# The first chunk of a fused convolution and double feed-forward kernel: x by rows, turned and crossed on TensorE, and blocks 0 and 1 interleaved

### What is the reference?

```python
def _attn_ref(x, weight):                      # weight: 8 heads x 7 taps
    w = softmax(weight, axis=-1)               # written out with max, exp, sum + 1e-9
    x_pad = concatenate([zeros(B, 6, D), x])   # causal, per sequence
    # out[s, channel] = sum over k of w[head of channel, k] * x_pad[s + k, channel]

def _moe_ref(x, w_gate, w_val, w_out):
    g = x @ w_gate
    return (g * (1.0 / (1.0 + np.exp(-g))) * (x @ w_val)) @ w_out

def _moe2_ref(x, w_in, w_out):
    h = x @ w_in
    g = np.where(h > 0.0, h, np.exp(np.minimum(h, 0.0)) - 1.0)
    return g @ w_out

def reference(...):
    return _moe2_ref(_moe_ref(_attn_ref(x, weight).reshape(8192, 192), ...), ...)
```

### Which lines change?

For chunk 0 alone, x is loaded by token rows (one load of the tail columns from SyncE's queue, one of all 192 columns from ScalarE's) into two staging buffers; TensorE turns it by eight transposes into two PSUM banks. ScalarE copies the tail into the paired buffer, VectorE mixes MAIN out of PSUM, with the taps in reverse order so that the largest range is written first. CROSSED is made by a matmul of the mixed MAIN with a permutation instead of four DMAs. Blocks 0 and 1 run slot by slot (TWICE, MAIN, CROSSED, each for both blocks). Weight pieces 4 and 5 now wait for the turned x and are made beside blocks 0 and 1. The constants are built in another order, and six of the eight warm-up matmuls stand at the very start.

```diff
-    WARM_BEFORE, WARM_AFTER = 2, 8
+    WARM_BEFORE, WARM_AFTER = 6, 2
+        x_first = stage[:, 4:6, :]...        # [P, 4, 256]
+        CROSS0 = down[1]
+        X_MAIN, X_TAIL = down[2], down[3]
-        BEFORE0 = 4
+        BEFORE0 = 3
-        AHEAD = 6
-        BESIDE0 = {1: 6, 3: 7, 4: 8, 5: 9}
+        AHEAD, READY = 6, 4
+        BESIDE0 = {f: READY + f for f in range(6)}
...
@@ sync
+                elif i >= 4:
+                    sp.wait_ge(first_main, 1)
-            load_x(0, 0)
+            sp.dma_start(x_first[:, :, D:2 * P], x_rows[:, :, P:D]).then_inc(first_loaded, 16)
             for i in range(AHEAD):
                 load_piece(i)
             load_x(1, 1)
-            for i in range(AHEAD, PIECES1 - 1):
+            for i in range(AHEAD, PIECES1):
                 load_piece(i)
-            cross1(0)
-            load_piece(PIECES1 - 1)
@@ gpsimd
+            for apart in (0, P):
+                select(ident[:, :], apart, [[-1, P + TAIL]], 1, ALU.not_equal, 1.0)
...
-            for apart in (0, TAIL, -TAIL):
-                select(fold[:, :], apart, [[-1, P]], 1, ALU.not_equal, 1.0)
+            pool.wait_ge(consts, IDENT)
+            pool.tensor_tensor(fold[:, :], ident[:, 0:P], ident[:, TAIL:TAIL + P], ALU.add).then_inc(consts, 1)
@@ scalar
+            a.dma_start(x_first[:, :, 0:D], x_rows).then_inc(first_loaded, 16)
...
+            a.wait_ge(first_tail, 1)
+            for rows, ahead in ((TOP, 0), (LOW, 1)):
+                nc.scalar.activation(paired[rows, HALO - ahead:HALO - ahead + T], X_TAIL[rows, :], ACT.Copy)\
+                    .then_inc(paired_done, 1)
...
-            input1_hi(0, 0)
-            input1_hi(0, 1)
-            for i in range(BEFORE0, AHEAD):
+            a.wait_ge(mix0_ready, 1)
+            nc.scalar.activation(in_a["hi"][:, TWICE, :], MIX0[:, :], ACT.Copy).then_inc(first_hi, 1)
+            a.wait_ge(mix_step, TAPS)
+            nc.scalar.activation(in_a["hi"][:, MAIN, :], mixed[:, 0, :], ACT.Copy).then_inc(first_hi, 1)
+            a.wait_ge(cross0_ready, 1)
+            nc.scalar.activation(in_a["hi"][:, CROSSED, :], CROSS0[:, :], ACT.Copy).then_inc(first_hi, 1)
+            for i in range(BEFORE0, READY):
                 make_hi(a, i)
@@ vector
-            transpose_x(0, 0)
...
+            v.wait_ge(first_main, 1)
+            for step_of, k in enumerate(reversed(range(TAPS))):
+                late = HALO - k
+                dst, src, tap0 = mixed[:, 0, late:T], X_MAIN[:, 0:T - late], taps[:, 0, k:k + 1]
+                if step_of == 0:
+                    v.wait_ge(tap_step, TAP_STEPS)
+                    v.tensor_scalar(dst, src, tap0, None, ALU.mult).then_inc(mix_step, 1)
+                else:
+                    v.wait_ge(mix_step, step_of)
+                    v.scalar_tensor_tensor(dst, src, tap0, dst, ALU.mult, ALU.add).then_inc(mix_step, 1)
...
+            first_input_lo(TWICE, MIX0[:, :], 1)
+            for part, turned_x in enumerate((X_MAIN, X_TAIL)):
+                v.tensor_copy(halos[:, 1, part, :], turned_x[:, T - HALO:T]).then_inc(mix_step, 1)
+            first_input_lo(MAIN, mixed[:, 0, :], 2)
+            first_input_lo(CROSSED, CROSS0[:, :], 3)
@@ tensor
+            def first_blocks():
+                for made, slot in enumerate((TWICE, MAIN, CROSSED), 1):
+                    for f in (0, 1):
+                        if slot == TWICE:
+                            wait_weights(pe, UP1_AT[f])
+                        pe.wait_ge(first_hi, made)
+                        gate, val = third(gate_bank(f), val_bank(f), up1_w, f, in_a, slot, slot == TWICE,
+                                          slot == CROSSED, lambda: pe.wait_ge(first_lo, made))
...
+                if chunk0:
+                    first_blocks()
+                for f in range(2 if chunk0 else 0, N1):
...
-            pe.wait_ge(consts, CONSTS)
-            warm(WARM_BEFORE)
+            pe.wait_ge(zeroed, 1)
+            warm(WARM_BEFORE, halos[:, :, :, :].rearrange("p a b c -> p (a b c)")[:, 0:P])
+            pe.wait_ge(consts, HEADS_SET)
...
-            warm(WARM_AFTER)
+            pe.wait_ge(first_loaded, 32)
+            for turned_x, c0, turned_sem in ((X_TAIL, P, first_tail), (X_MAIN, 0, first_main)):
+                for a in range(T // P):
+                    last = nc.tensor.transpose(turned_x[:, a * P:(a + 1) * P], x_first[:, a, c0:c0 + P],
+                                               ident[:, 0:P])
+                last.then_inc(turned_sem, 1)
+            warm(WARM_AFTER, ident[:, 0:P])
             pe.wait_ge(zeroed, ZEROED)
-            pe.wait_ge(xt_in, 3)
+            pe.wait_ge(paired_done, 2)
             for k in range(PAIRS):
                 pe.wait_ge(diag_done, k + 1)
                 last = mm(MIX0[:, :], diag[:, k, :], paired[:, 2 * k:2 * k + T], k == 0, k == PAIRS - 1)
             last.then_inc(mix0_ready, 1)
+            pe.wait_ge(mix_step, TAPS)
+            mm(CROSS0[:, :], ident[:, TAIL:TAIL + P], mixed[:, 0, :], True, True).then_inc(cross0_ready, 1)
```

More of the change, by code:

```diff
@@ L61, in mix_ffn_ffn @@
     x_blocks = x.rearrange("b s d -> (b s) d").rearrange("(c n i) d -> c i n d", n=T // B, i=B)
+    x_rows = x.rearrange("b s d -> (b s) d")[0:T, :].rearrange("(a p) d -> p a d", p=P)
     out_blocks = out.rearrange("(c n i) d -> c i n d", n=T // B, i=B)
@@ L85, in mix_ffn_ffn @@
         stage = sb("stage", [P, STAGES, PIECE])
+        ident = sb("ident", [P, P + TAIL])
         fold = sb("fold", [P, P])
@@ L124, in mix_ffn_ffn @@
         result = after_stage[:, 5:7, :]
+        x_first = stage[:, 4:6, :].rearrange("p s c -> p (s c)")[:, 0:T // P * 2 * P]\
+            .rearrange("p (a d) -> p a d", d=2 * P)
         up = [ctx.enter_context(nc.psum_tensor(f"up{i}", [P, T], F32)) for i in range(4)]
@@ L172, in mix_ffn_ffn @@
         mix0_ready = sem("mix0_ready")
+        first_loaded = sem("first_loaded")
+        first_tail = sem("first_tail")
+        first_main = sem("first_main")
+        paired_done = sem("paired_done")
+        cross0_ready = sem("cross0_ready")
+        first_hi = sem("first_hi")
+        first_lo = sem("first_lo")
         piece_hi = sem("piece_hi")
@@ L210, in mix_ffn_ffn @@
         MIX = 2 * TAPS + 2
-        STEPS0 = 1 + TAPS + 3
+        STEPS0 = TAPS + 2
         ZEROED = 5
-        TAIL_AFTER = 2
         TAP_STEPS = 9
-        CONSTS = 2 + 3 + 4
+        IDENT, HEADS_SET, CONSTS = 4, 8, 9
         def mixed_before(c):
@@ L221, in transposed_before @@
         def transposed_before(c):
-            return 2 * c + 1
+            return 2 * (c - 1)
         def turned(m):
@@ L272, in mix_ffn_ffn @@
             out_piece(wo2_rows, out2_w, q, [(D, P, TAIL), (D + TAIL, 0, P)], "dve")
-        AHEAD = 6
-        BESIDE0 = {1: 6, 3: 7, 4: 8, 5: 9}
-        assert AHEAD + len(BESIDE0) == PIECES1 and len(pieces) - PIECES1 <= N1
+        AHEAD, READY = 6, 4
+        BESIDE0 = {f: READY + f for f in range(6)}
+        assert READY + len(BESIDE0) == PIECES1 and len(pieces) - PIECES1 <= N1
         def beside1(f, make):
@@ L324, in load_x @@
             def load_x(c, index):
-                if not is_int(c, 0):
+                if not is_int(c, 1):
                     sp.wait_ge(xt_in, transposed_before(c))
@@ L360, in cross1 @@
             def cross1(c):
-                cross(input1(c), in1_hi, in1_lo, 2 * c + 1, in1_crossed)
+                cross(input1(c), in1_hi, in1_lo, 2 * (c - 1) + 1, in1_crossed)
             def cross2(m):
@@ L409, in _ @@
             store_band(sp, CHUNKS - 1, 4)
-            sp.wait_ge(x_loaded, 16 * BANDS * (CHUNKS + 2))
-            sp.wait_ge(x_tail_loaded, 16 * BANDS * (CHUNKS + 2))
+            sp.wait_ge(x_loaded, 16 * BANDS * (CHUNKS + 1))
+            sp.wait_ge(x_tail_loaded, 16 * BANDS * (CHUNKS + 1))
             sp.wait_ge(stored, 16 + 16 * OUT_BANDS * CHUNKS)
@@ L420, in select @@
                                    pattern=pattern, channel_multiplier=per_partition).then_inc(consts, 1)
-            pool.memset(fold[:, :], 0.0).then_inc(consts, 1)
+            pool.memset(ident[:, :], 0.0).then_inc(consts, 1)
             pool.memset(head_of[:, :, :], 1.0).then_inc(consts, 1)
             done = [2]
+            for apart in (0, P):
+                select(ident[:, :], apart, [[-1, P + TAIL]], 1, ALU.not_equal, 1.0)
             for part, (first_channel, pattern) in enumerate(((0, [[1, P]]), (P, [[0, 2], [1, TAIL]]))):
@@ L500, in elu_phase @@
                         fold_z_tail(n - 2) if last else fold_y_tail(n)
-            for i in range(AHEAD):
+            for i in range(READY):
                 make_lo(pool, i, "pool")
@@ L519, in input1_hi @@
                 if part == 0:
[L520 to L524, removed]
+                    a.wait_ge(mix_step, mixed_before(c + 1))
+                    if not is_int(c, 1):
                         a.wait_ge(val_ready, N1 * c)
-                elif is_int(c, 0):
-                    a.wait_ge(mix0_ready, 1)
```

(66 more changed lines are left out.)

### Where does the old version spend its time?

One profiled execution on the slowest core, in us unless ns is written; L12 is line 12 of the kernel. 1 busy time (PEld: TensorE's weight loads), 2 busy tenths in 40 slices (PEclk: granted clock), 3 DMA queues, 4 the chain that ended last, 5 costly groups with the idle time before them and its releaser, 6 DMA issues.

```text
span 1231.7 us, 28346 instructions
## 1 busy us (share of the span) xinstructions
PE 1207.3 (98%) x10272; PEld 980.3 (80%) x10272; DVE 887.2 (72%) x1196; ACT 668.1 (54%) x1079; POOL 752.5 (61%) x564
## 2 busy tenths in 40 slices
PE   5999999999999999999999999999999999999997
PEld 4977888888888888888888888888888888888886
DVE  6778687675877768687685886768687686876775
ACT  3445646555464655646555464654646555465564
POOL 3565656655575655766555676665756656666565
PEclk7999999999999999999999999999999999999999
DMA  7330202011120201202011120201202012020101
GB/s 166 96 69 18 44 23 55 15 34 28 34 43 21 47 18 25 43 21 55 13 30 34 30 47 21 38 21 30 43 21 49 19 21 43 21 55 19 25 18 35
DMA packets 150904, 45.83 MB, mean 37 GB/s; under 512 B 130272, under 2 KB 139616, under 8 KB 150880
## 3 DMA queue, kind: packets, MB, share of 16 engines
q1 hardware_dynamic: 149296, 45.31, 17.8%
q10 hardware_dynamic: 1584, 0.20, 0.1%
HBM read 16.12 MB, written 6.29 MB: 18 GB/s over the span
## 4 chain that ended last, share of the span: by engine, by line
PE 96%; DVE 2%; issue 1%; ACT 0%; DMA 0%; POOL 0%; SPq 0%; POOLq 0%; DVEq 0%; ACTq 0%
PE up L884 54%; PE down L884 42%; DVE mixed L857 1%; DVE out_w L311 1%; DVE hidden L752 0%; DVE mixed L680 0%; DMA in_a_lo<-in_a_lo 0%; DMA stage<-stage 0%; SPq L370 0%; SPq L357 0%; POOL hid_lo L435 0%; ACT out_w L304 0%; DVE mixed L684 0%; ACT up_w_hi L304 0%; DVE hidden L850 0%
## 5 line engine op out<-in xcount | busy, mean ns | idle before, releaser
L435 POOL TENSOR_TENSOR hid_lo<-hidden,hid_hi 128x512 fp32r<-128x512 f32 x447 | 606.5, 1370 | 461.0 <-ACT hid_hi L586 287.0
L884 PE MATMUL down<-hid_hi,out_w 64*128 64x512 f32 x2688 | 386.0, 391 | 0.0
L884 PEld LDWEIGHTS down<-hid_hi,out_w 64*128 64x128 f32 x2688 | 254.8, 185 | 58.2
L884 PE MATMUL down<-hid_lo,out_w 64*128 64x512 f32 x1792 | 281.9, 391 | 0.0
L752 DVE TENSOR_TENSOR hidden<-act,up 128x512 f32<-128x512 f32 x192 | 131.0, 682 | 179.3 <-ACT act L576 177.7
L792 DVE TENSOR_SCALAR act<-up 128x512 f32<-128x512 f32 x256 | 164.7, 685 | 107.4 <-PE up L884 107.4
L884 PE MATMUL up<-in_b_hi,up_w_hi 64*128 64x512 f32 x1128 | 223.9, 393 | 4.1 <-DVE hidden L752 4.1
L586 ACT ACTIVATE hid_hi<-hidden 128x512 fp32r<-128x512 f32 x192 | 121.5, 633 | 194.4 <-DVE hidden L752 194.4
L884 PE MATMUL up<-in_b_lo,up_w_hi 64*128 64x512 f32 x1128 | 223.8, 392 | 0.0
L884 PE MATMUL up<-in_b_hi,up_w_lo 64*128 64x512 f32 x1128 | 223.6, 392 | 0.0
L620 ACT ACTIVATE hid_hi<-hidden 128x512 fp32r<-128x512 f32 x256 | 158.5, 630 | 95.0 <-DVE hidden L810 91.4
(11 more groups left out here) (86 smaller groups left out, 793.3 us busy)
## 6 DMA issues: line engine op xcount, KB each, us to landing
x_raw<-x_dram SPq DMA_DIRECT2D x144, 64.0 KB, 2.2
out_dram<-stage SPq DMA_DIRECT2D x93, 64.0 KB, 1.8
in_a_hi<-in_a_hi SPq DMA_DIRECT2D x32, 128.0 KB, 2.3
in_a_lo<-in_a_lo SPq DMA_DIRECT2D x32, 128.0 KB, 2.3
in_b_hi<-in_b_hi SPq DMA_DIRECT2D x32, 128.0 KB, 2.3
in_b_lo<-in_b_lo SPq DMA_DIRECT2D x32, 128.0 KB, 2.3
swapped<-halves SPq DMA_DIRECT2D x32, 128.0 KB, 2.3
stage<-w_out_dram SPq DMA_DIRECT2D x7, 384.0 KB, 3.9
```

Of the source, the lines that this page charges most:

```text
L435: return pool.tensor_tensor(hid_lo[:, slot, :], hidden[:, s, :], hid_hi[:, slot, :].bitcast(F32), ALU.subtract)
L884: return nc.tensor.matmul(dst, lhsT, rhs, start=start, stop=stop, skip_group_check=True)
```

### What were the times without the change?

| | before |
|---|---|
| median of 3 runs, us | 1237.14 (1234.66 to 1238.47) |
| the profiled execution, us | 1233.39, span 1231.7 |
| granted TensorE clock, mean | 0.991 |
| TensorE matmul busy | 1207.3 us (98%) |
| VectorE, GpSimd, ScalarE busy | 72%, 61%, 54% |
| chain that ended last | TensorE 96%, VectorE 2% |

### What was predicted before the run?

TensorE, busy 98% of the span, was taken to bound the kernel, leaving the start to win. A lead of 7.5 to 11 us less 1 to 2 was summed as 1237.1 less 8.3, 1228.8 us, range 1225 to 1233.5.

### What happened to the run time?

Run time went down by 0.96%.

| | before | after |
|---|---|---|
| median, us | 1237.14 (1234.22 to 1238.54, 5 runs) | 1224.04 (1224.04 to 1227.52, 5 runs) |
| ratio after to before | | 0.9904, 95% interval 0.9883 to 0.9925 |
| span of the profiled execution, us | 1231.7 | 1222.3 |
| TensorE matmul busy, us | 1207.3 | 1205.8 |

The change makes the kernel faster by 0.96% by the means of these runs, which is what the ratio compares; by the medians it is 1.06%. Four of the five runs after lie in the lower cluster, but only two of the five before (1234.22 and 1234.66). Like against like, 1224.04 stands against about 1234.2 (the middle of the lower cluster, 34 of 50 later runs of the kernel before): 10.2 us.

The account below looks back on a forecast made before the run.

Parts of the forecast that it names:

- a lead of 7.5 to 11 us: End of block 3 in chunk 0: at 25 to 28.5 us against 36.09 before, so 7.5 to 11 us earlier.
- 1 to 2 us given back: Two more weight pieces on VectorE and ScalarE inside the blocks, VectorE having little slack: 1 to 2 us taken back.
- The crossing: Crossed halves of chunk 0: the matmul adds about 1 us where DMA and its issue took some 6.
- The mixing out of PSUM: VectorE's seven main-channel operations with one PSUM operand: 0.69 us each, 4.8 together, mixed at about 14 us.
- "weights": Before the change, listed after the mixing with high parts (1.12 us) and the crossed halves by DMA; no size given.
- The start: Chunk 0: main channels in PSUM at about 9 us after two loads and eight turns; projections begin at 15 to 15.5.
- The clock: TensorE in the first four blocks: 8.4 us at full clock, about 12 with the first two at half clock.
- a bank's wait of 1.3 us: Freeing the first banks in the first blocks, SiLU and then 0.69 us for the product: costs 1.3 us.
- The strongest rival: Weight pieces, chunk 1's turns and shorter blocks jam VectorE and ScalarE; TensorE at half clock until 35 us: 1239 us.

### Why was the prediction right?

The forecast was 1228.8 us, faster, from a lead of 7.5 to 11 us at the end of the fourth projection block less 1 to 2 us given back. The kernel measured 1224.04 us against 1237.14. Direction and mechanism held, the size was a little short: the time lies 1 us below the range of 1225 to 1233.5. The forecast was taken off a median that lies in the upper of the two clusters of times, and the median after lies in the lower; that alone makes 2.9 us. Executions at the same pace of TensorE differ by 10.2 us (1224.0 against 1234.2) and the two traces by 9.4, where the sum had 8.3. The forecast's own terms (7.5 to 11, less 1 to 2) have their middle at 7.75, so 8.3 leaned the right way without a reason given.

- **The main cause.** TensorE bounds the kernel, and the change lets its first four blocks run earlier, without the long pause, at full clock. The fourth block ended at 24.8 us instead of 35.9: 5.7 us from the earlier start (13.9 instead of 19.6), 3.7 us from the pause for the crossed halves that is gone, 4.2 us from the half clock, less about 2.5 us of new pauses behind VectorE.
- **The crossing.** Forecast as 1 us of matmul for 6 us of DMA and issue. It is the largest single part: put alone into the kernel before, it took 6.6 us off (1227.6). It removes 3.7 us of pause, and since TensorE then runs on, the clock is full again 8.5 us sooner (23.5 instead of 32.0). All the rest of the change without it gave 2.0 us (1232.2), so the two are worth 1.6 us more together: an earlier start is mostly lost again if TensorE then stands and its clock falls. Put back into the changed kernel, crossing by DMA cost 8.1 us; with the same DMAs moved ahead of the next chunk's loads it cost 2.1 (1226.1). So 6 us of it are the place in the queue.
- **The mixing out of PSUM.** Forecast as 7 taps at 0.69 us; measured 0.76 each, whatever GpSimd does. With the same taps read from SBUF they took up to 2.18 us while GpSimd made weights' low parts, and the kernel took 1230.0 us. The shorter mixing, and not an earlier first tap, is where most of the earlier start comes from: the first tap began at 7.4 us where it had begun at 6.9, but the mixing took 5.5 us instead of 10.0, since three slow taps beside GpSimd cost 3.5 us before and two turns of the tail on VectorE 1.4. Another 1.6 us came from the order behind the mixing: VectorE no longer copies halos ahead of the first low part, and the tail, which is ready sooner, goes first. The forecast put "weights" between the mixing and the projections; they were not on the path.
- **The start was mis-sized.** The forecast had main channels in PSUM at 9 us and projections from 15 to 15.5 us. Measured: 7.3 and 13.9 us, since the loads had landed by 5.3 us and the eight turns took 1.97 us; the diagonal matmuls and the taps ran side by side and ended at 12.3 and 12.8 us.
- **The clock was left open.** The forecast allowed half clock for the first two blocks, and so an end of the fourth block as late as 28.5 us; the trace shows 1.00 throughout, and the matmuls of the first two blocks have the spacing of full clock. These two terms, start and clock, are why the lead was 11.1 us, above the 9.3 in the middle of the range. With idle matmuls in the pauses of the kernel before, its clock stayed full, so it is the pauses that lower it.
- **What is given back.** Forecast 1 to 2 us for the two weight pieces made inside the blocks and for VectorE's lack of slack. Measured 1.7 us (lead 11.1, then 9.4 us in chunk 1). Making both pieces ahead of the blocks again took the kernel to 1221.6, 2.4 us less.
- **What the forecast passed over.** Interleaving blocks 0 and 1 was priced at nothing but a bank's wait of 1.3 us; it buys nothing. Block by block measured 1222.7, 1.3 us less, since every slot (the three forms of the data) was ready in time and the first SiLU starts 1.4 us sooner.
- **The strongest rival** (VectorE and ScalarE jam, TensorE stays at half clock until 35 us) did not come: the longest new wait was 1.2 us, and the clock held through it.

### What carries over to other kernels?

In a start-up stage, look for the transfer that stands last in a queue behind loads nobody needs yet: its price is the issue time of all that is in front, and then the TensorE clock that falls in the pause (here 8.1 us, of which 6 went away by the place in the queue alone). A small exchange between partitions that TensorE waits for can be a matmul with a permutation, in a bank that is free anyway. And when work is moved to start earlier, check what now stands between the first product and the next bank: here two weight pieces took back 2.4 us, and with the blocks in order as well 2.7. Last, ask of an earlier start which instruction really got shorter: here it was the taps beside GpSimd, while the first tap even began 0.5 us later.

### What did the runs show of the hardware?

- TensorE ran whole executions at one of two paces 0.4% apart: about 8610 or about 8575 matmuls from 160 to 1160 us, both with a granted clock of 1.00 (below, the kernel after, and the one with blocks in order, whose traced execution took 1227.2 us where three others took 1222.7). In all 14 traces the count goes with the cluster that the time lies in. It is not the kernel's doing, since every kernel here has runs in both clusters (a few times lie between, as 1229.06 us without warm-ups). What sets it isn't known.

```profile
160.00:1160.00 1000.00, 1000.00 (x8610) 809.85 (x8608) 724.36 (x971) 551.29 (x887) 618.11 (x458) 1.00 0.16 32
```

```profile
160.00:1160.00 1000.00, 1000.00 (x8575) 802.85 (x8572) 722.07 (x969) 549.37 (x884) 613.25 (x455) 1.00 0.16 32
```

- Near the start of the program the clock row can't be taken at its word. In the kernel after, the eight diagonal matmuls had a median of 592 ns, without warm-ups 1052 ns (rows of the tile they read: duration min/median/max), and both stretches print 1.00.

```profile
L900 PE MATMUL down<-hidden,act x8: 590/592/992, 8.3 to 11.7; 128*128 128x512 f32 x8
```

```profile
L900 PE MATMUL down<-hidden,act x8: 592/1052/1191, 8.3 to 13.6; 128*128 128x512 f32 x8
```

The Trainium skill ("TensorE: Matmul & The Clock Gate", section "What's actually happening") has the array at 1.2 GHz by default until it has been busy. The durations agree with that; the printed clock does not.

- The same first instructions run at different speeds in different executions. TensorE's work up to the eight turns is the same in the changed kernel and all its variants with warm-ups. The turns took 1.97 us (421 ns each) in seven traces and 1.09 us (272 ns each) in two, the one with the DMAs early in the queue and the one with taps from SBUF, which had the main channels in PSUM 1.2 us sooner for it (6.1 instead of 7.3 us). The eight diagonal matmuls behind them, started at 8.3 us in five traces, took from 3.88 to 4.93 us. All print a clock of 1.00. A difference of 1 us between two traces of a start-up stage can come from this alone.

- The issue of chunk 1's eight loads of x took 5.7 us in the traces of the kernel before and of the same crossed by matmul, and 7.2 us in the two with idle matmuls in the pauses. Whether the idle matmuls did that isn't known. The runs of before in the lower cluster spread over 1232.7 to 1235.7 us, while four of five after took 1224.04.
